# The last projection in 7 block products of 256 columns, with the sums of its activations made on GpSimd

## The chip, the cores and the metric

The kernel runs on one core of a Trainium2 chip. The metric is the device time of one execution in microseconds, from the core's first instruction to its last and what lies around them. Everything is float32; matmuls take operands of type float32r.

## What is computed

An attention with decay gives x (3072 tokens x 512). Two feed-forward parts follow. The second, with d_model 512 and d_ff 768, is the one that matters here:

```python
def _moe_ref(x, w1, w2, w3, w_out):      # first part, d_ff 1024
    a = x @ w1
    b = x @ w2
    h = a * b @ w3
    return (h @ w_out).astype(np.float32)

def _moe2_ref(x, w1, w2, w3, w_out):     # second part, d_ff 768
    h = np.maximum(np.maximum(x @ w1, x @ w2), x @ w3)
    return (h @ w_out).astype(np.float32)
```

The last projection is `h @ w_out` of the second part: (3072 x 768) times (768 x 512).

## The kernel before

**Precision.** Each float32 operand is split into a high part (float32r, made by ScalarE with `copy`, L1015) and a low part (what is left, made by VectorE with `minus`, L1278). `three` (L733) then multiplies in three matmuls: high x high (L734), high x low (L735), low x high (L736). Each matmul loads its own 128 x 128 weights.

**Seven products.** All large projections but the last use Strassen's scheme in Winograd's form: both factors are cut into 2 x 2 blocks, sums of blocks are made ahead, and 7 block products P0 to P6 replace 8. Three PSUM banks belong to a result, `BANK_OF` (L43) says which product goes to which, and TensorE adds some products in the bank itself. A *quad* q is one such set of 7 products. In between, other engines take sums out of the banks: ScalarE copies P0 (`snapshot`, "s1"), VectorE makes T = s1 + P1 (`make_t`), V = s1 + P4 (`make_v`), C22 = V + bank 2, C21 = s1 + P5, C12 = T + P6, and C11 is P0 + P3 in its bank. The next step of TensorE into a bank waits until the bank has been read: P4 for T, P5 for V, P6 for C22, and in the quad two further on P0 for C11, P1 for C21, P2 for C12.

**Stages.** In order: a fold of two weight matrices, the attention, `up1` (32 quads), `down1` (the projection behind it), `up2`, and the output. `up2` makes h2: 4 batches of 9 quads, 12 *pairs* of three quads each (one per weight matrix w1, w2, w3), joined by `max` on VectorE (`join_c11`, `join_c22`, `join_rest`). A product has 6 matmuls of 384 columns, a quad 42. The results of a pair, four blocks of 128 x 384, lie in `h2_set[pair % 2]`, and SyncE stores them to `h2_dram` (`store_h2`, L533). The weights of up2 come in 9 pieces (8 to 16); GpSimd makes four sums of each (L722 and L689, names `piece_sum`), ScalarE and VectorE split them (`split_piece`, `piece_low`), names `m_hi` and `m_lo`. The fourth sum of a piece waits until four of its low parts are made, and a quad's P0 in the first batch waits for its whole piece. At the change of a batch VectorE also makes the next batch's differences and low parts (L1374 to L1385, and `low_item`, names `xs_lo`).

**The output.** `out_tile(n)` (L975) is a plain product: 24 tiles of 128 tokens, each 6 inner blocks x 3 matmuls of 512 columns into a bank of its own. `h2_raw` has two buffers of 1152 KB, each used for three tiles; ScalarE makes `h2_hi` of it and copies each finished bank to `o_sb`, VectorE makes `h2_lo`, SyncE loads and stores. Eight banks rotate. The first tile stands between P4 and P5 of the last quad of up2. Each engine runs its list in the order in which the code is written, and waits on semaphores; all DMAs are issued by SyncE, in its order.

## Time and profile before

| | us |
|---|---|
| runs, median of 3 | 838.28 (837.22 to 838.98) |
| profiled execution, its own time | 835.62 |
| its span, first to last instruction | 833.8 |
| TensorE busy | 826.3 |
| VectorE busy | 558.1 |
| ScalarE busy | 272.0 |
| GpSimd busy | 139.7 |

The profile is of one execution. "Busy" counts overlapping instructions once. A matmul's own duration runs from its start to its modelled end and is longer than the distance to the next one. An instruction's wait is put down to what released it last.

### The profile page before, as it was taken

Reading aid. Unit: us, or ns where it says so; the run is one execution under the profiler, and the core shown is the slowest. Engines: PE = TensorE matmul, PEld = TensorE weight load, DVE = VectorE, ACT = ScalarE, POOL = GpSimd, SP = SyncE. Lnnn points to the kernel's source line nnn. Section 1 sums busy time; section 2 is a strip of 40 time slices with the busy share of each in tenths; the row PEclk is TensorE's granted clock in tenths of the full one; section 3 lists DMA queues with packets and bytes.
Section 4 is the critical chain, followed back from the end, with each engine's and each line's share of the span. In section 5 each row is a group of like instructions: output and inputs, shape, how many; then the busy total and the mean of one; then the engine's idle time right before and its main releaser. Section 6 shows DMA issues by size and latency. Waiting matters only on the chain.

```text
span 833.8 us, 14075 instructions
## 1 busy us (share of the span) xinstructions
PE 826.3 (99%) x5580; PEld 794.8 (95%) x5580; DVE 558.1 (67%) x966; ACT 272.0 (33%) x524; POOL 139.7 (17%) x134
## 2 busy tenths in 40 slices
PE   9999999999999999999999999999999999999998
PEld 7889999999999999999999999999999999988886
DVE  4868776875676667888878678966765776642220
ACT  4556561230221212355565322300300311223331
POOL 0035431241423223132311021000000000000000
PEclk9999999999999999999999999999999999999999
DMA  9759993124243245398796321030131131454531
GB/s 351 317 188 353 359 343 118 67 95 180 96 142 133 105 165 194 121 318 322 230 362 236 145 96 64 1 119 33 39 114 39 39 114 39 151 172 143 184 120 64
DMA packets 56881, 134.87 MB, mean 162 GB/s; under 512 B 4208, under 2 KB 33008, under 8 KB 54768
## 3 DMA queue, kind: packets, MB, share of 16 engines
q1 hardware_dynamic: 56816, 133.98, 44.5%
q8 instruction: 44, 0.72, 0.3%
q14 instruction: 21, 0.17, 0.1%
HBM read 84.68 MB, written 49.28 MB: 161 GB/s over the span
## 4 chain that ended last, share of the span: by engine, by line
PE 97%; DMA 1%; issue 0%; DVE 0%; ACT 0%; SPq 0%; POOLq 0%; DVEq 0%; ACTq 0%
PE bank L734 30%; PE bank L735 30%; PE bank L736 30%; PE bank L775 3%; PE bank L827 2%; PE bank L791 1%; PE bank L861 1%; DMA fold_raw<-fold 1%; DMA k_sb<-qkv 1%; DVE fold_lo L1278 0%; PE bank L810 0%; ACT fold_hi L1015 0%; SPq L423 0%; DVE m_lo L1278 0%; POOLq L146 0%
## 5 line engine op out<-in xcount | busy, mean ns | idle before, releaser
L734 PE MATMUL bank<-xs_hi,m_hi 128*128 128x384 f32 x504 | 168.6, 335 | 0.2 <-DVE m_lo L1278 0.2
L736 PE MATMUL bank<-xs_hi,m_lo 128*128 128x384 f32 x504 | 168.4, 334 | 0.0
L735 PE MATMUL bank<-xs_lo,m_hi 128*128 128x384 f32 x504 | 168.4, 334 | 0.0
L734 PE MATMUL bank<-xs_hi,w_hi 128*128 128x384 f32 x448 | 150.0, 335 | 0.0
L736 PE MATMUL bank<-xs_hi,w_lo 128*128 128x384 f32 x448 | 149.6, 334 | 0.0
L735 PE MATMUL bank<-xs_lo,w_hi 128*128 128x384 f32 x448 | 149.6, 334 | 0.0
L1397 DVE TENSOR_TENSOR temp<-temp,bank 128x384 f32<-128x384 f32 x152 | 82.9, 551 | 56.6 <-PE bank L736 56.4
L1397 DVE TENSOR_TENSOR h_set<-h_set,bank 128x384 f32<-128x384 f32 x140 | 77.4, 553 | 63.9 <-PE bank L736 59.1
L1015 ACT ACTIVATE h_set<-bank 128x384 f32<-128x384 f32 x56 | 27.6, 493 | 237.2 <-PE bank L736 237.2
L689 POOL TENSOR_TENSOR h_set<-h_set 128x384 f32<-128x384 f32 x64 | 69.7, 1089 | 186.9 <-DVE h_set L1449 162.9
L734 PEld LDWEIGHTS bank<-xs_hi,m_hi 128*128 128x128 f32 x504 | 94.6, 188 | 0.8 <-DVE m_lo L1278 0.5
L735 PEld LDWEIGHTS bank<-xs_lo,m_hi 128*128 128x128 f32 x504 | 94.6, 188 | 0.0
L736 PEld LDWEIGHTS bank<-xs_hi,m_lo 128*128 128x128 f32 x504 | 94.6, 188 | 0.0
L734 PEld LDWEIGHTS bank<-xs_hi,w_hi 128*128 128x128 f32 x448 | 84.1, 188 | 0.5 <-DVE temp L1397 0.3
L735 PEld LDWEIGHTS bank<-xs_lo,w_hi 128*128 128x128 f32 x448 | 84.1, 188 | 0.0
L736 PEld LDWEIGHTS bank<-xs_hi,w_lo 128*128 128x128 f32 x448 | 84.1, 188 | 0.0
L734 PE MATMUL bank<-hh_hi,wf_hi 128*128 128x384 f32 x224 | 74.9, 334 | 1.4 <-issue 1.4
L736 PE MATMUL bank<-hh_hi,wf_lo 128*128 128x384 f32 x224 | 74.8, 334 | 0.0
L735 PE MATMUL bank<-hh_lo,wf_hi 128*128 128x384 f32 x224 | 74.8, 334 | 0.0
L1278 DVE TENSOR_TENSOR hh_lo<-h_raw,hh_hi 128x768 fp32r<-128x768 f32 x56 | 56.9, 1046 | 15.3 <-ACT hh_hi L1015 15.1
L1015 ACT ACTIVATE hh_hi<-h_raw 128x768 fp32r<-128x768 f32 x56 | 44.6, 839 | 54.2 <-PE bank L736 49.0
L1278 DVE TENSOR_TENSOR h_lo<-h_raw,h_hi 128x768 fp32r<-128x768 f32 x24 | 22.8, 957 | 58.4 <-ACT h_hi L1015 58.4
(102 smaller groups left out, 1269.6 us busy)
## 6 DMA issues: line engine op xcount, KB each, us to landing
h_raw<-h_scratch SPq DMA_DIRECT2D x56, 384.0 KB, 5.9
h_scratch<-h_set SPq DMA_DIRECT2D x16, 768.0 KB, 3.4
h_scratch<-h_set SPq DMA_DIRECT2D x16, 576.0 KB, 2.9
h_scratch<-h_set SPq DMA_DIRECT2D x24, 384.0 KB, 3.0
h_raw<-h_scratch SPq DMA_DIRECT2D x8, 1152.0 KB, 6.4
k_sb<-qkv SPq DMA_DIRECT2D x12, 512.0 KB, 5.9
q_sb<-qkv SPq DMA_DIRECT2D x12, 512.0 KB, 6.6
v_sb<-qkv SPq DMA_DIRECT2D x12, 512.0 KB, 6.0
```

Of the source, the lines that this page charges most:

```text
L689: return nc.gpsimd.tensor_tensor(dst, a, b, ALU.subtract)
L734: nc.tensor.matmul(dst, w_hi, v_hi, start=first, stop=False, skip_group_check=True)
L735: nc.tensor.matmul(dst, w_hi, v_lo, start=False, stop=False, skip_group_check=True)
L736: return nc.tensor.matmul(dst, w_lo, v_hi, start=False, stop=last, skip_group_check=True)
L775: mm = nc.tensor.matmul(bank[2 * b + odd][:, cols], k_sb[i % 2][rows, b, cols], q_sb[i % 3][rows, b, cols], start=True, stop=True)
L791: mm = nc.tensor.matmul(bank[Y[odd]][g * DH:(g + 1) * DH, cols], state[rows, b, pair, :], q_sb[i % 3][rows, b, pair * P:(pair + 1) * P], s ...
L827: mm = nc.tensor.matmul(bank[Y[odd]][g * DH:(g + 1) * DH, cols], v_sb[i % 2][:, b, h * DH:(h + 1) * DH], probs[i % 2][:, b, odd, pair * P: ...
L861: mm = nc.tensor.matmul(bank[DSTATE][odd * DH:(odd + 1) * DH, cols], kt_sb[turn % 2][:, b, h * DH:(h + 1) * DH], v_sb[i % 2][:, b, h * DH: ...
L1015: return nc.scalar.activation(dst, src, ACT.Copy)
L1278: return nc.vector.tensor_tensor(dst, full, hi.bitcast(F32), ALU.subtract)
L1397: return nc.vector.tensor_tensor(dst, a, b, ALU.add)
```

## The change

**Output.** The factor h2 (3072 x 768) and the weights are cut into 2 x 2 blocks, and `out_product` makes 7 products per quad of 256 tokens, 12 quads in 6 groups g of two (mp = 0, 1). A product has 3 inner blocks x 3 matmuls of 256 columns. The order is P0, P1, P2, P4, P3, P5, P6, each for both quads of the group before the next. `w` numbers the 42 sets of activations. VectorE and ScalarE take the sums out of the banks as in the other projections, into `o_set` (four of them), and SyncE stores from there (`store_out`).

**Weights.** `mo` is loaded as four blocks, GpSimd makes four sums of 768 columns in `sums_of_mo`, and 7 items are split at places 4, 5 and 6 of the last batch of up2, where 3 were split at places 3, 4 and 5.

**Activations.** `h2_dram` has 7 sets of blocks where it had 4. SyncE stores three blocks of a pair (`store_blocks2`); then GpSimd overwrites the set in place with four sums (`sums_of_h2`), and SyncE stores those (`store_sums2`). ScalarE's first copy into a set waits for that store. `load_h2` loads one item of 128 x 3 x 256 (384 KB) into one of eight buffers; each run in DRAM is 256 elements.

```diff
+OUT_ORDER = (0, 1, 2, 4, 3, 5, 6)
+def products_done_out():
+    return {(2 * g + mp, n): 2 * (PRODUCTS * g + k) + mp + 1
+            for g in range(TILES_OUT // 2) for k, n in enumerate(OUT_ORDER) for mp in range(2)}
...
-        mo_raw = tile("mo_raw", 98304, [K2, D])
-        mo_hi = tile("mo_hi", R, [K2, D], F32R)
-        mo_lo = tile("mo_lo", R + 28672, [K2, D], F32R)
-        h2_raw = [tile(f"h2_raw{i}", a, [K2, HALF]) for i, a in enumerate((R + 43008, R + 91136))]
-        h2_hi = [tile(f"h2_hi{i}", a, [K2, HALF], F32R) for i, a in enumerate((R + 52224, 18432))]
-        h2_lo = [tile(f"h2_lo{i}", a, [K2, HALF], F32R) for i, a in enumerate((R + 61440, 27648))]
-        o_sb = [tile(f"o_sb{i}", 36864 + 2048 * i, [D]) for i in range(4)]
+        mo_raw = tile("mo_raw", 98304, [4, KH, D2])
+        mo_sum = [tile(f"mo_sum{i}", R + a, [KH, D2]) for i, a in enumerate((105472, 108544, 86016))]
+        mo_hi = tile("mo_hi", R + 28672, [PRODUCTS, KH, D2], F32R)
+        mo_lo = tile("mo_lo", R + 50176, [PRODUCTS, KH, D2], F32R)
+        h2_raw_at = [R + 91136 + 3072 * i for i in range(4)] + [98304 + 3072 * i for i in range(4)]
+        h2_raw = [tile(f"h2_raw{i}", a, [KH, 2 * P]) for i, a in enumerate(h2_raw_at)]
+        h2_at = [18432, 24576, 30720, 36864, 12288, 6144]
+        h2_hi = [tile(f"h2_hi{i}", a, [KH, 2 * P], F32R) for i, a in enumerate(h2_at)]
+        h2_lo = [tile(f"h2_lo{i}", a + 3072, [KH, 2 * P], F32R) for i, a in enumerate(h2_at)]
+        o_set = [tile(f"o_set{i}", R + a, [4, D2]) for i, a in enumerate((71680, 75776, 14336, 18432))]
...
+        down2 = up(3, 1, 2, None, ((2, 4, 6), (3, 5, 7)), None, None, None, None, None, None, o_set,
+                   {(half, t): half + 2 * t for half in range(2) for t in range(2)}, 2, [None], None, None,
+                   products_done_out())
...
+        MO_STEPS = {4: (0, 1), 5: (2, 3), 6: (4, 5, 6)}
...
-            def store_h2(pair):
+            def store_blocks2(pair):
                 sp.wait_ge(up2.c11_joined, 2 * (pair + 1))
                 sp.wait_ge(up2.joined, 6 * (pair + 1))
+                cols = slice(HALF * (pair // 3), HALF * (pair // 3 + 1))
+                sp.dma_start(h2_dram[:, 0:3, pair % 3, cols], h2_set[pair % 2][:, 0:3])\
+                    .then_inc(up2.stored[pair % 2], 16)
+            def store_sums2(pair):
+                sp.wait_ge(h2_sums, 4 * (pair + 1))
+                cols = slice(HALF * (pair // 3), HALF * (pair // 3 + 1))
+                sp.dma_start(h2_dram[:, 3:, pair % 3, cols], h2_set[pair % 2][:, :])\
+                    .then_inc(sums2_stored[pair % 2], 16)
+            def load_h2(w):
+                g, n = w // PRODUCTS, OUT_ORDER[w % PRODUCTS]
+                if w == 0:
+                    sp.wait_ge(up2.product, up2.done[9 * 3 + 4, 6])
+                if w == 4:
+                    sp.wait_ge(mo_split, PRODUCTS)
+                if w >= 8:
+                    sp.wait_ge(h2_split, w - 7)
+                if w % PRODUCTS == 0:
+                    pairs = 3 * ((2 * P * (g + 1) - 1) // HALF + 1)
+                    sp.wait_ge(sums2_stored[0], 16 * ((pairs + 1) // 2))
+                    sp.wait_ge(sums2_stored[1], 16 * (pairs // 2))
+                sp.dma_start(h2_raw[w % 8][:, :, :], h2_dram[:, H2_AT[n], :, 2 * P * g:2 * P * (g + 1)])\
+                    .then_inc(h2_loaded[w % 8], 16)
+            def store_out(q):
                 for t in range(2):
-                    sp.dma_start(h2_dram[pair // 3, :, t, pair % 3::3, :], h2_set[pair % 2][:, 2 * t:2 * t + 2])\
-                        .then_inc(up2.stored[pair % 2], 16)
+                    if t == 0:
+                        sp.wait_ge(down2.c11_copied, q + 1)
+                        sp.wait_ge(down2.c21_done, q + 1)
+                    else:
+                        sp.wait_ge(down2.c22_done, q + 1)
+                        sp.wait_ge(down2.c12_done, q + 1)
+                    first = 2 * P * q + t
+                    sp.dma_start(out[first:first + 2 * P - 1:2, :],
+                                 o_set[q % 4][:, 2 * t:2 * t + 2].rearrange("p h c -> p (h c)"))\
+                        .then_inc(down2.stored[q % 4], 16)
...
+                if pair == 11:
+                    for w in range(4, 8):
+                        load_h2(w)
+                if pair > 0:
+                    store_sums2(pair - 1)
                 if pair == 10:
...
-                store_h2(pair)
-            for n in range(24):
...
+                    for w in range(4):
+                        load_h2(w)
+                store_blocks2(pair)
+            for w in range(8, 42):
+                load_h2(w)
+                if w == 16:
+                    store_sums2(11)
+                if w % PRODUCTS == 5 and w >= 19:
+                    store_out(2 * (w // PRODUCTS) - 4)
+                    store_out(2 * (w // PRODUCTS) - 3)
...
+            def sums_of_h2(pair):
+                b11, b21, b22, b12 = [h2_set[pair % 2][:, i] for i in range(4)]
+                pool.wait_ge(up2.c11_joined, 2 * (pair + 1))
+                pool.wait_ge(up2.joined, 6 * (pair + 1))
+                pool.wait_ge(up2.stored[pair % 2], 16 * (pair // 2 + 1))
+                less(b22, b22, b12).then_inc(h2_sums, 1)
+                pool.wait_ge(h2_sums, 4 * pair + 1)
+                less(b12, b12, b11).then_inc(h2_sums, 1)
+                pool.wait_ge(h2_sums, 4 * pair + 2)
+                nc.gpsimd.tensor_tensor(b11, b22, b11, ALU.add).then_inc(h2_sums, 1)
+                pool.wait_ge(h2_sums, 4 * pair + 3)
+                less(b21, b21, b11).then_inc(h2_sums, 1)
...
+                s1, s2, s4 = [x[:, :, :] for x in mo_sum]
+                nc.gpsimd.tensor_tensor(s1, mo_raw[:, 1], mo_raw[:, 3], ALU.add).then_inc(mo_sums, 1)
+                pool.wait_ge(mo_sums, 1)
+                less(s2, s1, mo_raw[:, 0]).then_inc(mo_sums, 1)
+                less(mo_raw[:, 1], mo_raw[:, 0], mo_raw[:, 1]).then_inc(mo_sums, 1)
+                pool.wait_ge(mo_sums, 2)
+                less(s4, mo_raw[:, 2], s2).then_inc(mo_sums, 1)
+            for p in range(8, 15):
+                sums_of_m(p)
+            sums_of_h2(0)
+            for p in (15, 16):
+                sums_of_m(p)
+            for pair in range(1, 9):
+                sums_of_h2(pair)
+            sums_of_mo()
+            for pair in range(9, 12):
+                sums_of_h2(pair)
...
-            def out_tile(n):
-                k = n // 3
...
-                for kt in range(K2):
-                    if n % 3 == 0 and kt % 2 == 0:
-                        pe.wait_ge(h2_split, 3 * k + kt // 2 + 1)
-                    cols = slice(n % 3 * P, (n % 3 + 1) * P)
-                    mm = three(bank[(2 + n) % 8][:, :], h2_hi[k % 2][:, kt, cols], h2_lo[k % 2][:, kt, cols],
-                               mo_hi[:, kt], mo_lo[:, kt], kt == 0, kt == K2 - 1)
-                mm.then_inc(o_done, 1)
+            def out_product(g, k, mp):
+                q, n, w = 2 * g + mp, OUT_ORDER[k], PRODUCTS * g + k
+                if g == 0:
+                    if mp == 0:
+                        pe.wait_ge(mo_split, k + 1)
+                    if n == 0 and mp == 0:
+                        pe.wait_ge(down1.c21_done, 8)
+                        pe.wait_ge(down1.c12_done, 8)
+                    if n == 1 and mp == 0:
+                        pe.wait_ge(up2.c11_joined, 23)
+                    if n == 1 and mp == 1:
+                        pe.wait_ge(up2.c21_done, 35)
+                    if n == 2 and mp == 0:
+                        pe.wait_ge(up2.c12_done, 35)
+                    if n == 2 and mp == 1:
+                        pe.wait_ge(up2.c11_joined, 24)
+                else:
+                    if n == 0:
+                        pe.wait_ge(down2.c11_copied, q - 1)
+                    if n == 1:
+                        pe.wait_ge(down2.c21_done, q - 1)
+                    if n == 2:
+                        pe.wait_ge(down2.c12_done, q - 1)
+                if n == 3:
+                    pe.wait_ge(down2.s1_done, q + 1)
+                if n == 4:
+                    pe.wait_ge(down2.t_done, q + 1)
+                if n == 5:
+                    pe.wait_ge(down2.v_done, q + 1)
+                if n == 6:
+                    pe.wait_ge(down2.c22_done, q + 1)
+                if mp == 0:
+                    pe.wait_ge(h2_split, w + 1)
+                cols = slice(P * mp, P * (mp + 1))
+                for kt in range(KH):
+                    mm = three(bank_of(down2, q, n), h2_hi[w % 6][:, kt, cols], h2_lo[w % 6][:, kt, cols],
+                               mo_hi[:, n, kt], mo_lo[:, n, kt], OPENS[n] and kt == 0, kt == KH - 1)
+                mm.then_inc(down2.product, 1)
...
+            for w in range(42):
+                g, n = w // PRODUCTS, OUT_ORDER[w % PRODUCTS]
+                if n == 1:
+                    snapshot(down2, 2 * g)
+                    snapshot(down2, 2 * g + 1)
+                if w + 3 < 42:
+                    split_h2(w + 3)
+                if n == 5:
+                    copy_c11(down2, 2 * g)
+                    copy_c11(down2, 2 * g + 1)
...
-            for k in range(1, 8):
-                for part in range(3):
-                    low_h2(k, part)
+            for w in range(42):
+                g, n = w // PRODUCTS, OUT_ORDER[w % PRODUCTS]
+                if n == 0 and g > 0:
+                    make_c12(down2, 2 * g - 2)
+                    make_c12(down2, 2 * g - 1)
+                if n == 2:
+                    make_t(down2, 2 * g)
+                    make_t(down2, 2 * g + 1)
+                if n == 3:
+                    make_v(down2, 2 * g)
+                    make_v(down2, 2 * g + 1)
+                if n == 5:
+                    make_c22(down2, 2 * g)
+                    make_c22(down2, 2 * g + 1)
+                if n == 6:
+                    make_c21(down2, 2 * g)
+                    make_c21(down2, 2 * g + 1)
+                if w + 3 < 42:
+                    low_h2(w + 3)
+            make_c12(down2, 10)
+            make_c12(down2, 11)
...
```

In the diff `less` is a difference on GpSimd, `mo_item(n)` gives the n-th block or sum of the weights, and `H2_AT` the place of an item in `h2_dram`. Two of the new waits and the split steps aren't shown: `snapshot` of up2 waits for `sums2_stored` where it waited for `stored`, and `split_h2`, `low_h2`, `split_mo` and `low_mo` make the high and low part of one item.

GpSimd, from the last sum of weight piece 14 to the sums of pair 1. Before:

```order
L689 TENSOR_TENSOR piece_sum_0_139<-piece_raw_94,piece_sum_1_140 128x256
L722 TENSOR_TENSOR piece_sum_0_142<-piece_raw_95 128x256
L689 TENSOR_TENSOR piece_sum_1_143<-piece_sum_0_142,piece_raw_95 128x256
L689 TENSOR_TENSOR piece_sum_2_144<-piece_raw_95 128x256
L689 TENSOR_TENSOR piece_sum_0_142<-piece_raw_95,piece_sum_1_143 128x256
```

And now:

```order
L751 TENSOR_TENSOR piece_sum_0_139<-piece_raw_94,piece_sum_1_140 128x256
L751 TENSOR_TENSOR h_set_237<-h_set_237 128x384 x2
L803 TENSOR_TENSOR h_set_237<-h_set_237 128x384
L751 TENSOR_TENSOR h_set_237<-h_set_237 128x384
L784 TENSOR_TENSOR piece_sum_0_142<-piece_raw_95 128x256
L751 TENSOR_TENSOR piece_sum_1_143<-piece_sum_0_142,piece_raw_95 128x256
L751 TENSOR_TENSOR piece_sum_2_144<-piece_raw_95 128x256
L751 TENSOR_TENSOR piece_sum_0_142<-piece_raw_95,piece_sum_1_143 128x256
L784 TENSOR_TENSOR piece_sum_0_145<-piece_raw_96 128x256
L751 TENSOR_TENSOR piece_sum_1_146<-piece_sum_0_145,piece_raw_96 128x256
L751 TENSOR_TENSOR piece_sum_2_147<-piece_raw_96 128x256
L751 TENSOR_TENSOR piece_sum_0_145<-piece_raw_96,piece_sum_1_146 128x256
```

The four sums of pair 0 (`h_set_237` is `h2_set[0]`) now stand between pieces 14 and 15. After the last sum of piece 16, the last row, come those of pair 1; before, the program ended there.

VectorE, the first group of the output stage. Before, the whole stage is low parts; these are the first of it:

```order
L1278 TENSOR_TENSOR h_lo_250<-h_raw_246,h_hi_248 128x768 x3
L1278 TENSOR_TENSOR h_lo_249<-h_raw_245,h_hi_247 128x768 x3
L1278 TENSOR_TENSOR h_lo_250<-h_raw_246,h_hi_248 128x768 x3
L1278 TENSOR_TENSOR h_lo_249<-h_raw_245,h_hi_247 128x768 x3
L1278 TENSOR_TENSOR h_lo_250<-h_raw_246,h_hi_248 128x768 x3
```

And now, with the numbers of the buffers:

```order
L1415 TENSOR_TENSOR h2_lo3_265<-h2_raw3_251,h2_hi3_259 128x768
L1415 TENSOR_TENSOR h2_lo4_266<-h2_raw4_252,h2_hi4_260 128x768
L1534 TENSOR_TENSOR o_set0_268<-o_set0_268,bank4 128x256
L1534 TENSOR_TENSOR o_set1_269<-o_set1_269,bank5 128x256
L1415 TENSOR_TENSOR h2_lo5_267<-h2_raw5_253,h2_hi5_261 128x768
L1415 TENSOR_TENSOR h2_lo0_262<-h2_raw6_254,h2_hi0_256 128x768
L1534 TENSOR_TENSOR o_set0_268<-o_set0_268,bank4 128x256
L1534 TENSOR_TENSOR o_set1_269<-o_set1_269,bank5 128x256
```

Sums of a bank (T, then V, of both quads) now stand between the low parts.

## Rows read from the trace of the kernel before

**Rows 1.** The page: busy time by engine, and the chain that ended last.
```profile
PE 826.3 (99%) x5580; PEld 794.8 (95%) x5580; DVE 558.1 (67%) x966; ACT 272.0 (33%) x524; POOL 139.7 (17%) x134
...
PE 97%; DMA 1%; issue 0%; DVE 0%; ACT 0%; SPq 0%; POOLq 0%; DVEq 0%; ACTq 0%
```
**Rows 2.** Groups by shape, TensorE: count, then busy us and mean ns.
```profile
L734 PE MATMUL bank<-xs_hi,m_hi 128*128 128x384 f32 x504 | 168.6, 335 | 0.2 <-DVE m_lo L1278 0.2
...
L736 PE MATMUL bank<-mo_hi,h_lo 128*128 128x512 f32 x144 | 56.1, 389 | 0.0
...
L734 PE MATMUL bank<-mo_hi,h_hi 128*128 128x512 f32 x144 | 56.0, 389 | 0.0
```
**Rows 3.** In order of time, TensorE: start us, own duration us; both projections.
```profile
728.19 0.33 PE L736 MATMUL bank<-xs_hi,m_lo 128*128 128x384 f32 x1
...
730.27 0.33 PE L736 MATMUL bank<-xs_hi,m_lo 128*128 128x384 f32 x1
...
826.24 0.39 PE L736 MATMUL bank<-mo_hi,h_lo 128*128 128x512 f32 x1
...
830.32 0.39 PE L736 MATMUL bank<-mo_hi,h_lo 128*128 128x512 f32 x1
```
**Rows 4.** Windows: length, busy by engine, granted clock, DMA share, GB/s.
```profile
304.00:305.00 1.00, 1.00 (x8) 1.00 (x7) 0.00 (x0) 0.00 (x0) 0.00 (x0) 1.00 0.88 327
...
306.00:307.00 1.00, 1.00 (x7) 1.00 (x6) 1.00 (x3) 0.00 (x0) 0.00 (x0) 1.00 0.97 186
760.00:780.00 20.00, 20.00 (x89) 16.54 (x89) 4.76 (x5) 6.66 (x10) 0.00 (x0) 1.00 0.52 178
```
**Rows 5.** In order of time, weight loads behind a wait (PEld).
```profile
526.37 0.19 PEld L734 LDWEIGHTS bank<-xs_hi,m_hi 128*128 128x128 f32 x1 [0.48 <-DVE m_lo L1278]
...
526.48 0.19 PEld L735 LDWEIGHTS bank<-xs_lo,m_hi 128*128 128x128 f32 x1
```
**Rows 6.** Groups by shape, VectorE.
```profile
L1397 DVE TENSOR_TENSOR temp<-temp,bank 128x384 f32<-128x384 f32 x152 | 82.9, 551 | 56.6 <-PE bank L736 56.4
...
L1338 DVE TENSOR_TENSOR probs<-bank,table 128x512 f32<-128x512 f32 x48 | 29.8, 682 | 8.8 <-PE bank L775 8.8
L1278 DVE TENSOR_TENSOR h_lo<-h_raw,h_hi 128x768 fp32r<-128x768 f32 x24 | 22.8, 957 | 58.4 <-ACT h_hi L1015 58.4
```
**Rows 7.** In order of time: the old output stage's first and last steps.
```profile
736.94 0.55 DVE L1397 TENSOR_TENSOR temp<-temp,bank 128x384 f32<-128x384 f32 x1 [0.56 <-PE bank L736]
...
738.35 1.82 DVE L1278 TENSOR_TENSOR h_lo<-h_raw,h_hi 128x768 fp32r<-128x768 f32 x2
...
830.75 0.60 ACT L1015 ACTIVATE o_sb<-bank 128x512 f32<-128x512 f32 x1 [3.48 <-PE bank L736]
831.37 0.33 SPq L663 DMA_DIRECT2D out<-o_sb  x1
```
**Rows 8.** In order of time, GpSimd (POOL) and VectorE (DVE) near each other.
```profile
311.86 4.30 POOL L689 TENSOR_TENSOR h_set<-h_set 128x384 f32<-128x384 f32 x4 [8.65 <-DVE h_set L1449]
...
524.57 0.79 POOL L689 TENSOR_TENSOR piece_sum<-piece_raw,piece_sum 128x256 f32<-128x256 f32 x1 [10.35 <-DVE m_lo L1278]
524.67 0.96 DVE L1278 TENSOR_TENSOR m_lo<-piece_sum,m_hi 128x256 fp32r<-128x256 f32 x1
...
525.89 0.42 DVE L1278 TENSOR_TENSOR m_lo<-piece_sum,m_hi 128x256 fp32r<-128x256 f32 x1 [0.26 <-ACT m_hi L1015]
526.24 0.95 DVE L1380 TENSOR_TENSOR t_buf<-x_raw 128x768 f32<-128x768 f32 x1
...
529.31 0.95 DVE L1278 TENSOR_TENSOR xs_lo<-x_raw,xs_hi 128x768 fp32r<-128x768 f32 x1
```
**Rows 9.** DMA issues on the page: count, KB each, median us to landing.
```profile
h_scratch<-h_set SPq DMA_DIRECT2D x24, 384.0 KB, 3.0
```
**Rows 10.** In order of time: V of quad 8, and TensorE's product behind it.
```profile
535.12 0.54 DVE L1397 TENSOR_TENSOR v_temp<-temp,bank 128x384 f32<-128x384 f32 x1
...
535.85 0.34 PE L734 MATMUL bank<-xs_hi,m_hi 128*128 128x384 f32 x1
```

More of the change, by code:

```diff
@@ L24 @@
 HALF = SEQ // 2
+D2 = D // 2
+KH = K2 // 2
+TILES_OUT = TOKENS // (2 * P)
 ROUNDS = BATCH // 2 * CHUNKS
@@ L282, in up @@
                       sem(f"c22_done{tag}"), sem(f"c12_done{tag}"), sem(f"joined{tag}"),
-                      [sem(f"stored{tag}_{i}") for i in range(2)])
+                      [sem(f"stored{tag}_{i}") for i in range(len(results))])
         H_AT = {0: 0, 3: 1, 6: 2, 1: 3, 2: 4, 4: 5, 5: 6}
+        H2_AT = {0: 0, 3: 1, 6: 2, 1: 3, 5: 4, 4: 5, 2: 6}
         BLOCKS = {(0, 0): 0, (0, 1): 2, (1, 0): 3, (1, 1): 6}
@@ L403, in bank_of @@
         def bank_of(u, q, n):
-            return bank[u.banks[q % 2][BANK_OF[n]]][:, 0:HALF]
+            return bank[u.banks[q % 2][BANK_OF[n]]][:, 0:D2 if u is down2 else HALF]
         def slot_of(u, b, n):
@@ L705, in _, with sums_of_m @@
                 less(x[5], x[3], x[1]).then_inc(h_sums, 1)
-            for p in range(8, 17):
+            def sums_of_m(p):
                 made = 4 * (p - 8)
@@ L1008, in _ @@
             up_projection(up2)
-            for n in range(1, 24):
-                out_tile(n)
+            for w in range(1, 42):
+                for mp in range(2):
+                    out_product(w // PRODUCTS, w % PRODUCTS, mp)
         @block.scalar
@@ L1087, in snapshot @@
                 group = q // u.weights
-                if u.weight(q) == 0 and group >= 2:
-                    act.wait_ge(u.stored[group % 2], 16 * u.stores * (group // 2))
+                sets = len(u.results)
+                if u is up2 and u.weight(q) == 0 and group >= sets:
+                    act.wait_ge(sums2_stored[group % sets], 16 * (group // sets))
+                elif u.weight(q) == 0 and group >= sets:
+                    act.wait_ge(u.stored[group % sets], 16 * u.stores * (group // sets))
                     if u is up1:
@@ L1254, in _ @@
                     split_item(up2, b + 1, 5)
[L1255 to L1256 removed]
+                if b == 3 and place in MO_STEPS:
+                    if place == 4:
                         act.wait_ge(mo_loaded, 16)
[L1258 to L1260 removed]
+                        act.wait_ge(up2.product, up2.done[9 * 3 + 3, 6])
+                    for k in MO_STEPS[place]:
+                        split_mo(k)
                 if b == 3 and place == 7:
[L1262 to L1273 removed]
+                    split_h2(0)
+                    split_h2(1)
+            for w in range(42):
[8 more added lines that the diff above has]
+                    copy_c11(down2, 2 * g + 1)
         @block.vector
```

126 lines of the change are left out of this document (51 added, 75 removed).

## The prediction, made before the changed kernel ran

> **What bounds the kernel now.** I read the page first: TensorE is busy for 99% of the span and the chain that ended last is 97% TensorE [rows 1]. So time is made of matmuls, and only two things count: how many there are and how far apart they start, and every wait that TensorE gets anew. The table of groups by shape gives the last projection: 3 lines of 144 matmuls of 512 columns, 432 in all; the other projections use 384 columns [rows 2]. A matmul's "mean ns" (389, 335) is its latency and can't be used as a price, since the next starts before it ends. The price is the distance of starts. In the list in order of time two starts of line 736 with twelve matmuls between them are 730.27 - 728.19 = 2.08 us apart: 173.3 ns for 384 columns. At the end, 18 matmuls take 830.32 - 826.24 = 4.08 us: 226.7 ns for 512 columns [rows 3]. The granted clock is 1.00, the level of 2.4 GHz, in every window read [rows 4].
>
> **The matmuls.** 128 more columns cost 53.3 ns, which is 2.4 columns per ns, so both distances are columns / 2.4 plus the same 13.3 ns. For 256 columns this line gives 106.7 + 13.3 = 120.0 ns. Removed: 432 x 226.7 = 97.9 us. Added: 12 quads x 7 products x 3 inner blocks x 3 passes = 756 matmuls of 256 columns, 756 x 120.0 = 90.7 us. Difference: **-7.2 us**. So 12.5% fewer columns give only 7% of the stage, because the fixed 13.3 ns is now paid 756 times.
>
> Each matmul loads its own weights, and with short matmuls the load could set the pace. The row for this is a place where TensorE had just waited and nothing was streaming: the load at 526.37 is followed by the next at 526.48 [rows 5]. A load thus holds up the next step for 0.11 us at most, less than 0.120. The lower bound of the distance, if the 13.3 ns is itself something that only long streams show, is those 0.11 us: 756 x 0.11 = 83.2 us, -14.7 us. The upper bound is 0.13 us (load and a part of the fixed cost in a row, 0.11 + 0.013 rounded up), 98.3 us, +0.4 us. I take 120.0, since two lengths lie exactly on the line and 256 is one step further.
>
> The Trainium skill, "TensorE: Matmul & The Clock Gate", section "Back-to-back issue gap", has columns / 2.4 + 2.5 ns between starts; by it the stage would go from 93.2 to 82.5 us, a gain of 10.7. The trace doesn't agree with the constant: it has 13.3 ns at two lengths.
>
> **What is new on VectorE and ScalarE in the output stage.** Before, VectorE only makes low parts (957 ns each) and has nothing to hand back. Now a group of two quads (14 products, 14 x 1.08 = 15.1 us) has 7 low parts and 10 sums of a 256-column bank. 384 columns take 551 and 512 take 682 ns, so 256 take some 420 [rows 6]: 7 x 0.957 + 10 x 0.42 = 10.9 us of 15.1. I went through the waits of one group with t = 0 at its first product. P4 wants T at 6.5; T waits for P1 (4.3) and is there at 4.9. P5 wants V at 10.8; V is there by 9.3. P6 at 13.0 wants C22, there by 11.1. The next group's P1 at 17.3 wants C21 copied out, done at 13.6, and its P2 at 19.4 wants C12, done at 15.7. Each has 1.5 us or more to spare, since two quads alternate in the banks. Price 0.
>
> **The way into the stage.** The first two products (2.2 us) replace the first out tile (4.1 us) between products of the last quad. VectorE ends the old stage with the last bank sum (736.94, which I put 0.3 us behind the last product's end), two joins and then the low part at 738.35, 1.4 us on [rows 7]. Now it goes on with low, low, T: +0.9, +0.9, +0.4, so the first T is there about 0.3 + 1.4 + 2.2 = 3.9 us after that end, and the product that reads it stands four products (4.3 us) behind it. 0, with 0.4 us to spare; up to +1 if GpSimd is in the way.
>
> **The new sums on GpSimd in the x @ w stage (up2).** Twelve times four operations of 384 columns; one set of four takes 4.30 us where the same is done in the first projection [rows 8]. A pair of sums has 21.8 us (126 matmuls x 173.3 ns), so GpSimd and the chain join, store (3 us), sums (4.3), store (3) keep up; a store of h_set lands 3.0 us after its issue [rows 9]. SyncE's new wait for the sums stands ahead of the next pair's store alone, and ScalarE's first copy into a set (with its next splits behind it) waits for a store that ends some 11 us after the join, while the set is due one pair, 21.8 us, after it: 0. What they cost is felt on VectorE: where a GpSimd operation runs, a VectorE operation with both inputs in SBUF is held. At 524.57 GpSimd works for 0.79 us, and the low part at 524.67 takes 0.96 instead of the 0.42 that the next takes [rows 8]: 0.54 us for one meeting. Operations that read a bank don't show it. Mostly VectorE has idle time for that. One place has none: GpSimd waits until 525.36 for the last sum of the last weight piece, and in the new order the four sums of pair 1 stand right behind it, ready since about 520. They run from 525.4 to about 530, and there VectorE has the last low part, for which TensorE is waiting (525.89; TensorE resumes at 526.38), a difference (526.24) and a low part (529.31) [rows 5, 8]. After that VectorE works without a gap to V of quad 8, 535.12 to 535.66; the product that reads V starts at 535.85 [rows 10], 0.15 us behind it. Three meetings x 0.54 = 1.6 us late; less about 0.2 of idle time and 0.15 of slack: **+1.3 us** on TensorE. Lower bound 0 (no meeting), upper 4 operations x 0.54 = 2.2. The sums of pair 0 meet low parts at 501 to 504 where V has more than a microsecond; the four sums of the weights run about 683 to 690, where the last pair of that batch has idle gaps on VectorE: 0 each, up to +0.5.
>
> The Trainium skill, "SBUF — State Buffer", section "Who interferes with whom", says that the two engines lock a shared pair of ports, and that the second fully blocks where VectorE has two SBUF inputs and GpSimd reads SBUF. The trace agrees, with 0.96 against 0.42 us. By a full block of the remaining 1.1 us at each meeting the term would be some 3 us, not 1.3.
>
> **DMA.** In up2 the stores of h2 grow from 4 to 7 blocks, and nobody waits for their end but the sums and the next copy into the set. In the output stage 34 loads of 393 KB, 24 stores of 262 KB and 1.4 MB of late h2 stores make 21.0 MB in 90.7 us, 231 GB/s. A load now has runs of 1 KB. The four loads of wf have such runs too, and their windows show 327 GB/s at a share of 0.88 and, at one time, 186 at 0.97; the output stage now moves 178 at a share of 0.52 [rows 4]. At 327 the engines are 70% busy, and eight buffers let a load be some 15 us early. Price 0.
>
> **The end.** Now: last start 830.32, copy 830.75 to 831.35, store at 831.37, end 833.8 [rows 7]. Then: last start, 0.3 us, one sum of 0.42, store behind two others. 0, from -0.2 to +0.5.
>
> **Sum.** -7.2 + 1.3 = -5.9 us. The profiled execution took 835.62 (span 833.8), which becomes 829.7; the median of the runs is 838.28, 2.7 above it, and becomes **832.4**. The forecast's own range is 830.5 to 834.5.
>
> **Rivals.**
> (a) Shorter distance: the fixed cost shrinks with the stream, 110 ns. For it: the 0.11 us of a lone load [rows 5]. Against: 13.3 ns at both lengths [rows 3]. -14.7 + 1.3: 824.9; half way, at 115 ns, 828.6. Chance 0.08 for all of it. (The rule of the Trainium skill quoted above, a gain of 10.7 in "TensorE: Matmul & The Clock Gate", would stand here, near 829.)
> (b) Handing over costs more: the sums lock VectorE for the rest of each GpSimd operation, or each of the six groups of the output stage loses 0.5 to 1 us on a wait. Against: the spare times above. +2 to +5 on the forecast: 834.5 to 837.5. Chance 0.13, of it 0.04 within 0.2% of before.
> (c) DMA becomes the bound, the case that ends slower. Place: the loads of h2 in the output stage. At the 186 GB/s of the worst window [rows 4] 21.0 MB take 113 us instead of 90.7: 832.4 + 22 = 854.7. It decides from 231 GB/s down, and the kernel is slower than before below 21.0 / 96.6 = 217 GB/s. Against it: 327 GB/s in the windows next to it. Chance 0.05, with longer waits of TensorE at the start of the stage counted in.
> The forecast has 0.74.
>
> **Chances.** About 0.2% (1.7 us) is what a measurement can tell from no change. Faster 0.91, same 0.04, slower 0.05. The range 826.5 to 836.5 takes in the forecast, most of (b) and a part of (a).
>
> **What would show it.** Right: 756 matmuls whose starts lie 120 ns apart; a stage of 91 us; TensorE's waits new only near 526 and 536, with VectorE as releaser, 1.3 us in sum; DMA share 0.65 to 0.75 in the stage. Wrong: starts 110 or 130 ns apart; TensorE waiting on low parts of h2 with a DMA behind them (c); TensorE waiting on T or V once a group (b).

## The result: 830.65 us, and the profile after

The changed kernel takes 830.65 us (median of 4 runs, 829.89 to 832.32), the kernel before beside it 837.88 us (median of 4, 837.22 to 838.98). The ratio is 0.9925, with a 95% interval of 0.9909 to 0.9941: faster by 0.6% to 0.9%, which is 4.9 to 7.6 us. Forecast were 832.4 us and a range of 826.5 to 836.5. The profiled execution took 831.05 us (span 829.3), after 835.62 before.

The page of the changed kernel, busy time and chain, as in [rows 1]:

```profile
PE 820.8 (99%) x5904; PEld 805.0 (97%) x5904; DVE 603.2 (73%) x1048; ACT 282.5 (34%) x546; POOL 200.9 (24%) x186
...
PE 94%; DMA 2%; DVE 2%; issue 1%; ACT 0%; SPq 0%; POOL 0%; DVEq 0%; POOLq 0%; ACTq 0%
```

There are 324 more matmuls, and TensorE is still the bound. Its share of the chain fell from 97% to 94%, and DVE, 0% before, has 2%: the handing over costs something somewhere. The groups by shape (as [rows 2]) and the last starts in order of time (as [rows 3]):

```profile
L834 PE MATMUL bank<-mo_hi,h_hi 128*128 128x256 f32 x252 | 71.3, 283 | 0.0
```

```profile
824.75 0.28 PE L834 MATMUL bank<-mo_hi,h_hi 128*128 128x256 f32 x1
...
825.71 0.28 PE L836 MATMUL bank<-mo_hi,h_lo 128*128 128x256 f32 x1
```

Three such groups make 756 matmuls. Eight steps take 0.96 us: 120.0 ns, the forecast distance. The stage in windows (as [rows 4], but of 91 us and of 20 us near its start; the five busy times are those of TensorE, its weight loads, VectorE, ScalarE and GpSimd, then come the granted clock, the DMA share and GB/s):

```profile
735.00:826.00 91.00, 90.99 (x754) 90.79 (x752) 60.63 (x105) 38.25 (x63) 5.82 (x4) 1.00 0.69 228
```

```profile
740.00:760.00 20.00, 20.00 (x169) 20.00 (x168) 15.19 (x25) 9.46 (x15) 5.82 (x4) 1.00 1.04 352
```

TensorE has no idle time in it. VectorE works for two thirds of it, and DMA has 0.69 at 228 GB/s (forecast 0.65 to 0.75), though the 20 us from 740 run at full share (1.04; a share a little above 1 stands for full engines).

What was given back lies in up2. TensorE's waits between 480 and 560 us, before and after (line waited for: us in total, times, longest):

```profile
PE bank L734 <- DVE m_lo L1278: 0.2, 1, 0.2
```

```profile
PE bank L834 <- DVE v_temp L1534: 0.6, 2, 0.4
PE bank L834 <- DVE m_lo L1415: 0.6, 1, 0.6
```

The wait in the profile is shorter than the gap between the starts around it (0.64 us in a distance of 0.97), and the next distance is longer too (0.28 instead of 0.17), so distances of starts are a better measure. A small one (0.21 us near 514) stands in both kernels alike. Before, one distance stands out there (525.88 to 526.38, 0.50 us instead of 0.17, and the next has 0.28). Now there are three: 0.77 us from 506.89, 0.97 from 527.51 and 0.55 from 537.87, each followed by one of 0.28. Less 0.17 for each start that is 0.70 + 0.91 + 0.49 = 2.10 us, against 0.44 before: 1.66 us more.

The first of the three was priced at 0. GpSimd and VectorE of the changed kernel there, in order of time:

```profile
499.44 2.11 POOL L751 TENSOR_TENSOR h_set<-h_set 128x384 f32<-128x384 f32 x2 [1.21 <-DMA h_scratch<-h_set]
501.63 1.00 POOL L803 TENSOR_TENSOR h_set<-h_set 128x384 f32<-128x384 f32 x1
502.60 2.45 DVE L1415 TENSOR_TENSOR m_lo<-piece_sum,m_hi 128x256 fp32r<-128x256 f32 x3
502.72 1.17 POOL L751 TENSOR_TENSOR h_set<-h_set 128x384 f32<-128x384 f32 x1
503.85 0.92 POOL L784 TENSOR_TENSOR piece_sum<-piece_raw 128x256 f32<-128x256 f32 x1
504.85 0.80 POOL L751 TENSOR_TENSOR piece_sum<-piece_sum,piece_raw 128x256 f32<-128x256 f32 x1
504.97 2.17 DVE L1415 TENSOR_TENSOR m_lo<-piece_raw,m_hi 128x256 fp32r<-128x256 f32 x3
505.61 0.92 POOL L751 TENSOR_TENSOR piece_sum<-piece_raw 128x256 f32<-128x256 f32 x1
507.06 0.54 DVE L1534 TENSOR_TENSOR v_temp<-temp,bank 128x384 f32<-128x384 f32 x1
```

and of the kernel before:

```profile
498.06 0.74 POOL L689 TENSOR_TENSOR piece_sum<-piece_sum,piece_raw 128x256 f32<-128x256 f32 x1
498.75 0.75 POOL L689 TENSOR_TENSOR piece_sum<-piece_raw 128x256 f32<-128x256 f32 x1
501.65 1.09 DVE L1278 TENSOR_TENSOR m_lo<-piece_sum,m_hi 128x256 fp32r<-128x256 f32 x3
502.66 1.09 DVE L1278 TENSOR_TENSOR m_lo<-piece_raw,m_hi 128x256 fp32r<-128x256 f32 x3
```

Six low parts took 2.1 us and now take 4.5. They meet not only the tail of the four new sums. The three sums of a weight piece, which before were done by 499.5, now stand behind the new ones in GpSimd's queue and fall on the second three low parts as well. V (507.06) follows without a gap, and TensorE waits for it.

The other two places belong to pair 1 (VectorE and GpSimd, then TensorE behind the waits):

```profile
526.96 2.34 POOL L751 TENSOR_TENSOR h_set<-h_set 128x384 f32<-128x384 f32 x2
529.38 1.62 POOL L803 TENSOR_TENSOR h_set<-h_set 128x384 f32<-128x384 f32 x1
527.54 0.89 DVE L1415 TENSOR_TENSOR m_lo<-piece_sum,m_hi 128x256 fp32r<-128x256 f32 x1 [0.26 <-ACT m_hi L1135]
528.36 1.76 DVE L1517 TENSOR_TENSOR t_buf<-x_raw 128x768 f32<-128x768 f32 x1
530.04 0.54 DVE L1534 TENSOR_TENSOR v_temp<-temp,bank 128x384 f32<-128x384 f32 x1
...
528.49 0.45 PE L834 MATMUL bank<-xs_hi,m_hi 128*128 128x384 f32 x1 [0.64 <-DVE m_lo L1415]
538.42 0.45 PE L834 MATMUL bank<-xs_hi,m_hi 128*128 128x384 f32 x1 [0.21 <-DVE v_temp L1534]
```

The last low part takes 0.89 us instead of 0.42, the difference behind it 1.76 instead of 0.95 ([rows 8] has both): 0.47 and 0.81 us more, where the forecast had 0.54 for each meeting. The second fits a hold until GpSimd's running operation has ended (at 529.30, 0.94 us after 528.36) and some 0.8 us of VectorE's own. The Trainium skill, "SBUF — State Buffer", section "Who interferes with whom", says that a VectorE instruction with two inputs in SBUF contends with a GpSimd one that reads SBUF, and one with a single SBUF input doesn't. The trace agrees: the sum of a bank at 530.04 keeps its 0.54 us in the middle of a GpSimd operation (529.38 to 531.00).

### The profile page after: what moved, and what is told of

Same layout as the page of the kernel before. It is cut to its first block, busy times and chain, and to the rows that moved or that the text cites. A ratio compares the mean times of both kernels' runs of the same rounds, so it can differ in the third digit from the quotient of the medians.

```text
span 829.3 us, 15029 instructions
## 1 busy us (share of the span) xinstructions
PE 820.8 (99%) x5904; PEld 805.0 (97%) x5904; DVE 603.2 (73%) x1048; ACT 282.5 (34%) x546; POOL 200.9 (24%) x186
## 4 chain that ended last, share of the span: by engine, by line
PE 94%; DMA 2%; DVE 2%; issue 1%; ACT 0%; SPq 0%; POOL 0%; DVEq 0%; POOLq 0%; ACTq 0%
PE bank L834 29%; PE bank L835 29%; PE bank L836 29%; PE bank L875 2%; PE bank L927 2%; DMA kt_sb<-qkv 1%; PE bank L961 1%; PE bank L891 1%; DMA fold_raw<-fold 1%; DVE m_lo L1415 1%; DVE xs_lo L1415 0%; DVE fold_lo L1415 0%; ACT kt_sb L1181 0%; DVE temp L1534 0%; PE bank L910 0%
## 5 line engine op out<-in xcount | busy, mean ns | idle before, releaser
L751 POOL TENSOR_TENSOR h_set<-h_set 128x384 f32<-128x384 f32 x100 | 109.8, 1098 | 349.5 <-DVE h_set L1586 162.8
L835 PE MATMUL bank<-mo_lo,h_hi 128*128 128x256 f32 x252 | 71.3, 283 | 0.0
L836 PE MATMUL bank<-mo_hi,h_lo 128*128 128x256 f32 x252 | 71.3, 283 | 0.0
L834 PE MATMUL bank<-mo_hi,h_hi 128*128 128x256 f32 x252 | 71.3, 283 | 0.0
```

Of the source, the lines that this page charges most:

```text
L751: return nc.gpsimd.tensor_tensor(dst, a, b, ALU.subtract)
L834: nc.tensor.matmul(dst, w_hi, v_hi, start=first, stop=False, skip_group_check=True)
L835: nc.tensor.matmul(dst, w_hi, v_lo, start=False, stop=False, skip_group_check=True)
L836: return nc.tensor.matmul(dst, w_lo, v_hi, start=False, stop=last, skip_group_check=True)
```

## The experiments

Twelve runs follow. Distances are those of TensorE's starts. Of this kernel some 0.2% can be told apart by time, and several of the effects are smaller, so the traces carry those verdicts. Kernels that were timed together share a chip and the runs of the kernel before.

**The cost of the new sums: taken away.**

```diff
-                b11, b21, b22, b12 = [h2_set[pair % 2][:, i] for i in range(4)]
+                cols = 1 if pair < 2 else HALF
+                b11, b21, b22, b12 = [h2_set[pair % 2][:, i, 0:cols] for i in range(4)]
```

> The changed kernel, with the four GpSimd sums of pairs 0 and 1 in up2 cut to 1 of their 384 columns (the other columns of these sums are left out). In the changed kernel's trace TensorE has start distances above its 173 ns behind 506.89 (0.70 us), 527.51 (0.91) and 537.87 (0.49), together 1.66 us more than before. Theory (these sums hold up VectorE operations that have two inputs in SBUF): 506.9 goes to nothing, 527.5 goes back to about 0.44 and 538 to nothing, so the kernel is 1.3 to 1.7 us faster than the changed one, about 829.2. Rival (the waits come from the longer stores or from run to run noise): the three gaps stay within 0.2 us of what they are, and the time stays at 830.7.

829.4 us, ratio to before 0.9913 (0.9886 to 0.9939): by time not to be told from the changed kernel. Its trace tells it. TensorE's waits between 480 and 560 us are one line, that of the kernel before:

```profile
PE bank L835 <- DVE m_lo L1416: 0.2, 1, 0.2
```

The distances at 507 and 538 are gone and that at 527.3 is 0.51 us. All 1.66 us come from the sums of pairs 0 and 1. The stores were left as in the changed kernel, so they are not the cause. Ten more pairs cost nothing.

**The cost of the new sums: alone.** The kernel before, with `sums_of_h2` as in the changed kernel, and

```diff
+                    if u is up2:
+                        act.wait_ge(h2_sums, 4 * (group - 1))
```

> The kernel before, with the GpSimd sums alone added: after each pair's store in up2 the four in-place sums of h_set are made, in the changed kernel's order on GpSimd, and ScalarE's first copy into a set waits for them. Nobody reads the sums; the last projection stays as before. Theory: this is the whole cost of the sums for TensorE, +1.3 us (forecast) to +1.7 us (as the changed trace has it) on the kernel before, 839.2 to 839.6 beside 837.9, with the same new gaps near 505, 526 and 536. Rival (the new gaps come from the new stores, from the mo sums or from the other layout of memory): under 0.3 us.

839.47 us (12 runs), before 836.35; ratio 1.0032 (1.0021 to 1.0043), +1.8 to +3.6 us: a sure loss, larger than either figure expected. The waits of the same stretch:

```profile
PE bank L757 <- DVE v_temp L1422: 1.1, 2, 0.9
PE bank L757 <- DVE m_lo L1303: 0.6, 1, 0.6
```

The places are the same three. The first is dearer (a distance of 1.22 us from 507.90): in this kernel the sums of pair 0 start 2.64 us ahead of the six low parts (500.97 and 503.61) and in the changed kernel 3.16 us (499.44 and 502.60). So they run 0.5 us further into them, and the low parts take 2.89 + 2.17 us instead of 2.45 + 2.17. By the distances the three places cost 2.1 us here, and another 0.3 us are lost at the entry of the last projection (734.45). So the size of this term hangs on half a microsecond in a neighbour's place.

**Moving the sums.** GpSimd makes three sums of a weight piece, then waits for a low part, then makes the fourth. The new sums go into that wait:

```diff
+            for pair in range(2):
+                sums_of_m(15 + pair, late=False)
+                sums_of_h2(pair)
+                sums_of_m(15 + pair, early=False)
```

> The changed kernel with another order on GpSimd: the first three sums of weight piece 15, then the h2 sums of pair 0, then the last sum of piece 15; and the same for piece 16 and pair 1. Nothing is left out. Theory (a meeting of a GpSimd sum with a VectorE low part for which TensorE waits is what costs): the h2 sums run in the time in which GpSimd had only waited for the last split of a piece, about 3 to 5 us earlier, and do not meet the last low parts; the gaps behind 506.9, 527.5 and 537.9 lose 0.7 to 1.5 us together, 829.2 to 830.0. Rival (a set of four sums costs VectorE the same wherever it stands): the gaps only move, and the time stays at 830.7 or rises by up to 1 us.

829.63 us, ratio 0.9908 (0.9890 to 0.9925). The distances at 507 and 538 are gone, but the one near 527 grew to 1.31 us (from 526.43): 0.8 us regained of 1.66, at the low end. The sums of pair 1 now ran from 521.08 to 525.5 and met three other low parts, and they made the last sum of the piece late. The fourth sum was then moved alone, behind V of quad 7:

```diff
+            pool.wait_ge(up2.v_done, 8)
+            last_sum_of_h2(1)
```

> As the run with the sums spread (first three sums of a weight piece, h2 sums, last sum of the piece), but the fourth h2 sum of pair 1 is made last, after V of quad 7. Nothing is left out. In the run with the sums spread one gap had grown, 526.43 with 1.31 us instead of 0.50 in the kernel before: its h2 sums of pair 1 ran 521.08 to 525.5 and met three low parts at 524.56 (2.44 us instead of 1.64), which also made the last sum of the piece late. Theory (only meetings with VectorE operations that read SBUF alone cost): without the fourth sum in that place the gap goes back to 0.5 to 0.8 us, TensorE waits in up2 as in the kernel before, and the kernel is 1.4 to 1.7 us faster than the changed one (ratio to before near 0.9905). Rival (the late low part has another cause, GpSimd's own lag): the gap stays at 1.3 and the time is that of the run with the sums spread.

> The changed kernel itself, unaltered, so that the versions of the GpSimd order have it beside them on the same chip. Expected: 0.9925 of the kernel before, as in its first timing, and the same three new gaps (about 507, 527.5 and 538; 1.66 us over before). If the gaps differ by more than 0.3 us between its two profiles, differences of that size between two kernels are not to be read from one profile.

The changed kernel again: 830.23 us (six runs, 829.10 to 831.50), ratio 0.9922 (0.9905 to 0.9938), and the three distances within 0.02 us of those of its first profile. With the fourth sum moved: **828.57 us** (six runs, 827.08 to 828.79), ratio 0.9901 (0.9885 to 0.9916). No run of the one lies among those of the other; the medians are 1.7 us apart, the size of what the three places cost. (The profiled executions are 4.4 us apart, 831.50 and 827.08. Of that 1.7 us lie at the three places and the other 2.7 ahead of 370 us, where neither differs from the other in the code: chance of one execution.) Its waits from 350 to 560 us:

```profile
PE bank L851 <- DVE m_lo L1432: 0.2, 1, 0.2
```

and where the fourth sum went, beside VectorE's sums of banks:

```profile
526.17 0.55 DVE L1551 TENSOR_TENSOR v_temp<-v_temp,bank 128x384 f32<-128x384 f32 x1
526.22 1.01 POOL L751 TENSOR_TENSOR h_set<-h_set 128x384 f32<-128x384 f32 x1 [2.38 <-DVE v_temp L1551]
526.65 0.55 DVE L1575 TENSOR_TENSOR h_set<-h_set,bank 128x384 f32<-128x384 f32 x1
```

Neither engine is held. This kernel leaves nothing out and is faster than both: the gain of the matmuls, and no wait of TensorE left in up2 that the kernel before didn't have.

**The distance of short matmuls.** The output stage's products with fewer columns, then also with fewer weights:

```diff
-                    mm = three(bank_of(down2, q, n), ...
-                               mo_hi[:, n, kt], mo_lo[:, n, kt], ...
+                    mm = three(bank_of(down2, q, n)[:, 0:128], ...
+                               mo_hi[:, n, kt, 0:128], mo_lo[:, n, kt, 0:128], ...
```

> The changed kernel with the matmuls of the last projection cut to 128 of their 256 columns (half of each product is left out; everything else runs as it is). It asks what a weight load for each matmul allows. Theory (distance = columns / 2.4 + 13.3 ns at every length): 66.7 ns between starts, the 756 matmuls take 50.4 us, TensorE is then no longer the bound of the stage and VectorE with 10.9 us of 15.1 a group must come up: between 790 and 800 us, and stretches of matmuls at 66.7 ns. Rival (a lone load's 0.11 us is a floor): starts are never closer than 105 to 110 ns, the stage takes 80 to 83 us, time 820 to 823.

> The changed kernel with the matmuls of the last projection cut to 192 of their 256 columns (a quarter of each product is left out). With 128 columns the starts were 111.7 ns apart, where the line of 384 and 512 columns would give 66.7. Theory (two regimes: a flat floor for the weight load, and the line above it): 111.7 ns at 192 columns too, since the line gives 93.3; with 120.0 at 256 the change of regime then lies between, near 236 columns. Rival (the distance bends gradually, so 256 already pays a part of the load): between 113 and 118 ns at 192. Time 824 to 825 by the first, 825 to 829 by the second.

> The changed kernel with the matmuls of the last projection cut to 128 of their 256 columns, and their weights to 64 of 128 tokens (three quarters of each product are left out; VectorE and ScalarE do their full work). With 128 and with 192 columns, and full weights, the starts were 111.67 ns apart. Theory (that floor is the load of 128 weight columns): with 64 weight columns the load takes half, and the starts are as far apart as the line has it, 128 / 2.4 + 13.3 = 66.7 ns, in stretches; the stage is then bound by VectorE, 10 us a group, so 797 to 805 us in all. Rival (the floor is a fixed cost of a matmul and its weight load, whatever their size): 111.7 ns again, 824 us.

With 128 columns 824.2 us; 18 steps take 2.01 us:

```profile
759.97 0.28 PE L835 MATMUL bank<-mo_lo,h_hi 128*128 128x128 f32 x1
...
761.98 0.27 PE L835 MATMUL bank<-mo_lo,h_hi 128*128 128x128 f32 x1
```

With 192 columns 826.01 us, and 18 steps from 759.77 again end at 761.78:

```profile
759.77 0.27 PE L835 MATMUL bank<-mo_lo,h_hi 128*128 128x192 f32 x1
...
761.78 0.27 PE L835 MATMUL bank<-mo_lo,h_hi 128*128 128x192 f32 x1
```

Both have 111.7 ns. With 128 columns and 64 weight columns, 33 steps take 1.98 us, 60.0 ns:

```profile
750.31 0.22 PE L836 MATMUL bank<-mo_hi,h_lo 128*64 128x128 f32 x1
...
752.29 0.22 PE L836 MATMUL bank<-mo_hi,h_lo 128*64 128x128 f32 x1
```

(804.67 us in all, near the top of the expected range. VectorE is busy for 17 to 18 of 20 us there, so that it alone is the bound then isn't shown.) Each of these three kernels was run once, so the verdicts rest on the distances, not on the times. Below some length the load of 128 weight columns sets the distance, flat at 111.7 ns, and half the weights nearly halve it. Where the line columns / 2.4 + 13.3 crosses 111.7 lie 236 columns: 256 stands only just on the line's side. The rival that the distance bends gradually falls. The 60.0 ns lie below the 66.7 of the line, so its 13.3 ns also hold for 128 weight columns only; what they are made of stays open. The Trainium skill, "TensorE: Matmul & The Clock Gate", section "LDWEIGHTS (loading the stationary operand)", puts a load at weight columns / 1.2, by which an estimate is 106.7 and 53.3 ns. The measured distances are 5 and 6.7 ns above. Whether the 60.0 ns are a floor of the load isn't shown, since the stream of 128 columns alone, 128 / 2.4, is 53.3 ns as well.

**DMA's room.** Each load of h2 (w from 8) once more, into a scratch tensor; then every second one:

```diff
+                if w >= 8:
+                    sp.dma_start(copy_dram[w], h2_dram[:, H2_AT[n], :, 2 * P * g:2 * P * (g + 1)])\
+                        .then_inc(mo_loaded, 16)
```

> The changed kernel with every load of h2 in the last projection (w = 8 to 41) followed by a second DMA that copies the same block, in the same runs of 1 KB, to a scratch tensor that nobody reads: 13.4 MB more, 34.4 instead of 21.0 MB in the stage. Theory (the stage has room: the engines moved 352 GB/s in 740 to 760 and 237 on average): at some 350 GB/s 34.4 MB need 98 us instead of 90.7, so DMA becomes the bound and the kernel is 5 to 15 us slower than the changed one (836 to 846), with TensorE waiting for loads in most groups. Rival (the eight buffers and the 15 us of lead hide it, or two queues' worth of requests raise the rate to 380 GB/s and more): under 2 us. Rival on the other side (mixed with stores the rate falls to the 186 GB/s of the worst window before): 185 us for the stage, 90 us slower.

> The changed kernel with every second load of h2 in the last projection copied once more to a scratch tensor that nobody reads (17 copies, 6.7 MB; 27.7 instead of 21.0 MB in the stage). With every load copied the stage ran at 385 GB/s and was some 10 us longer. Theory (at that rate the demand is what counts, hidden until it fills the stage): 27.7 MB / 385 GB/s = 72 us of 90.7, so nothing is lost, within 0.5 us of the changed kernel (830.2). Rival (what costs is the place in the queue: stores and loads wait behind the copies one by one): half of the loss, 4 to 6 us.

All loads doubled: 840.97 us, ratio 1.0060 (1.0043 to 1.0077), 10.7 us above the changed kernel timed beside it. Windows, then the waits of ScalarE and TensorE from 730 us:

```profile
760.00:780.00 20.00, 15.78 (x120) 15.58 (x118) 9.04 (x17) 6.72 (x11) 0.00 (x0) 0.91 1.08 383
```

```profile
ACT o_set L1140 <- DMA out<-o_set: 25.6, 8, 6.3
...
PE bank L839 <- DVE o_set L1539: 6.3, 2, 4.2
```

The bound came by way of the output, not of the loads as expected. ScalarE can't copy a bank into `o_set` before the old stores have landed. The high parts of h2 stand behind that copy in its list, a low part that needs one stands ahead of the sums in VectorE's, and TensorE waits for the sums, 6.3 us in two waits:

```profile
771.30 0.38 ACT L1140 ACTIVATE o_set<-bank 128x256 f32<-128x256 f32 x1 [6.31 <-DMA out<-o_set]
773.35 0.96 DVE L1420 TENSOR_TENSOR h_lo<-h_raw,h_hi 128x768 fp32r<-128x768 f32 x1 [7.38 <-ACT h_hi L1140]
774.23 0.74 DVE L1539 TENSOR_TENSOR o_set<-o_set,bank 128x256 f32<-128x256 f32 x2
```

The stage is 10.4 us longer by its starts: 6.9 us lie in three distances (4.50, 2.35 and 0.40 us), 2.8 us in 30 starts at the lower clock (0.91 granted in this window and in the one from 800 to 820). TensorE waited 4.22 us, and soon after its starts are 0.21 us apart (775.43, 775.65, 775.86), the level of 1.2 GHz:

```profile
774.70 0.39 PE L839 MATMUL bank<-mo_hi,h_hi 128*128 128x256 f32 x1 [4.22 <-DVE o_set L1539]
...
775.43 0.42 PE L841 MATMUL bank<-mo_hi,h_lo 128*128 128x256 f32 x1
775.65 0.42 PE L839 MATMUL bank<-mo_hi,h_hi 128*128 128x256 f32 x1
```

Half the loads doubled: 829.74 us, ratio 0.9928 (0.9903 to 0.9952), no loss and no wait of TensorE in the stage, though DMA is full for 60 us of it (365, 387 and 384 GB/s from 740 to 800):

```profile
760.00:780.00 20.00, 20.00 (x169) 20.00 (x168) 13.13 (x24) 8.61 (x14) 0.00 (x0) 1.00 1.08 387
```

So the stage can carry a third more bytes (27.7 MB) for nothing, and 34.4 not.

**VectorE's room.** Each low part of h2 twice (w from 3), then three of seven:

```diff
+                if w >= 3:
+                    minus(h2_lo[w % 6][:, :, :], h2_raw[w % 8][:, :, :], h2_hi[w % 6][:, :, :]).then_inc(mo_loaded, 1)
+                    dve.wait_ge(mo_loaded, 16 + w - 2)
```

> The changed kernel with every low part of h2 in the last projection computed twice by VectorE (39 more operations of 0.96 us), everything else as it is. It asks what VectorE's spare time in the stage is worth. Theory (VectorE is hidden until its work fills a group): 10.9 + 7 x 0.96 = 17.6 us of VectorE against 15.1 us of TensorE a group by the terms of the prediction; by the changed trace (60.6 us busy in 91 us, 10.1 a group) 16.8. VectorE becomes the bound and the kernel is 1.7 to 2.5 us a group slower over six groups, less a lead of 2 us: +8 to +13 us, 838 to 843. Rival (six sets of buffers and the waits by semaphore leave VectorE hidden even so): under 2 us. Rival (each late low part is paid in full): 39 x 0.96 = 37 us.

> The same with three of seven low parts of a group computed twice (16 more operations of 0.96 us): 10.9 + 2.9 = 13.8 us of VectorE against 15.1 us of TensorE a group. Theory (spare time of 1.5 us and more at each handing over): no start distance in the stage above 122 ns beyond those at its beginning, time within 0.5 us of the changed kernel (830.2). Rival (a group is tight at one handing over, so that work in the wrong place costs even when the sum fits): +0.3 to +1 us in each of six groups, 832 to 836.

All: 840.49 us, some 10 us above the changed kernel, with VectorE at 19.7 of 20 us in every window from 740 to 820:

```profile
760.00:780.00 20.00, 19.46 (x161) 19.22 (x161) 19.72 (x30) 8.44 (x14) 0.00 (x0) 1.00 0.76 230
```

Three of seven: 830.99 us, ratio 0.9945 (0.9922 to 0.9968), within 0.8 us of the changed kernel's two medians:

```profile
740.00:760.00 20.00, 19.54 (x162) 19.30 (x161) 18.83 (x28) 8.55 (x15) 6.55 (x4) 1.00 0.97 316
760.00:780.00 20.00, 20.00 (x169) 20.00 (x168) 17.18 (x29) 9.01 (x15) 0.00 (x0) 1.00 0.84 265
```

From the second group on, 2.9 us more of VectorE are hidden in full. The first loses 0.8 us, a little of it near 747.7 (two distances of 0.18 and 0.19 us) and most at the way in (0.73 us from 740.52). There one low part of 0.96 us ahead of the first T cost 0.73 - 0.12 = 0.61 us, so some 0.35 us were to spare.

## Why the prediction was right, and where it missed

- **Matmuls, -7.2 us: right.** 756 starts 120.0 ns apart. Rival (a), 110 ns, is out: the 0.11 us of a lone load in [rows 5] is a floor (111.7 ns, measured) that 256 columns don't reach.
- **The sums of h2, +1.3 us: mechanism right, mis-sized, and one step failed.** Measured were 1.66 us. That the sum came out within 0.4 us is in part luck, since two errors offset each other. Pair 1 cost less than forecast: 0.91 - 0.44 + 0.49 = 0.96 us, since two operations were held, not three (the low part of xs, now at 532.01, takes 0.95 us as before). (The 0.15 us of slack taken off there reads 0.19 in [rows 10], 535.85 less 535.66, too little to matter.) Pair 0, "0 each, up to +0.5", cost 0.70. The step that failed is that its sums meet low parts "where V has more than a microsecond". The room was there, some 1.7 us (2.4 us of delay came through as 0.7), but the delay was counted too small: the piece sums that the new ones push back in GpSimd's queue meet low parts too.
- **VectorE and ScalarE in the stage, 0: right.** No wait, and room for 2.9 us more a group from the second on.
- **The way in, 0 with 0.4 us to spare: right.** Measured to spare: 0.35. The sums of mo, 0: no distance stands out near 683 to 690.
- **DMA, 0: right,** rival (c) did not come. Its price was worked out from 186 GB/s in a window of 1 us; with the loads doubled, in whole or in half, windows of 20 us move 365 to 387 GB/s. The kernel meets its bound between 27.7 and 34.4 MB.
- **Rival (b), handing over costs more: in part.** It came in up2 alone, 0.4 us beyond the forecast, not in the output stage.
- **The end, 0: right,** 829.3 - 825.71 = 3.6 us behind the last start, 3.5 before.

The terms as measured give -7.2 + 1.66 = -5.5 us. The two timings of the changed kernel gave 7.2 and 6.5 us between medians, with intervals of the ratio from 0.9905 to 0.9941 (5 to 8 us), in which 5.5 lies. Between the two profiles it is 4.6: in this one execution work ahead of the first projection was 1.6 us later (its first matmul started at 118.24 and at 119.87, and in the other twelve profiles of this study anywhere from 118.31 to 120.65, though no edit adds or moves anything ahead of it). TensorE, before and after:

```profile
116.88 0.78 PE L810 MATMUL bank<-q_sb,state 64*64 64x128 f32 x14
```

```profile
118.51 0.71 PE L910 MATMUL bank<-q_sb,state 64*64 64x128 f32 x12
```

and a distance at 364 to 366 us, which no edit touches, was 0.7 us shorter (1.09 for 1.75; it had between 0.2 and 2.0 us in the profiles of this study). Such places are what 0.2% of uncertainty consists of.

## What to carry to other kernels

Work that is put on an idle engine's queue displaces what stands behind it there. Draw both queues around each insertion point, and count each meeting with an engine that shares its way to SBUF, for the displaced work too; then look for a place where that engine reads banks. A scheme that trades columns for more, shorter matmuls earns by the distance of their starts. Once the weight load is longer than the stream of columns, cutting columns shortens that distance no more. With 128 weight columns that is below some 236 columns here, so the next halving of this tile would gain only 8 ns a matmul.

## What was not expected of the hardware

- Half the weight columns bring the starts from 111.7 to 60.0 ns at 128 columns, below what the line of longer matmuls gives.
- A DMA stream with runs of 1 KB held 365 to 387 GB/s for 60 us beside a TensorE that never waited, though a window of 1 us with such runs had shown 186.
- Waiting costs twice: after 4.22 us without work TensorE's starts of 256 columns stand 0.21 instead of 0.12 us apart for a while, at a granted clock of 0.91 in that window. With the second such place that made 2.8 of the 10.4 us that the stage lost.
